# Strassen's seven products for two of three chunks of the dense experts' first product

**Profiler page.** The page is one execution under the profiler, slowest core; times in us unless marked ns, Lnnn a source line. Parts: engine busy times, 40 slices in busy tenths (PEclk is TensorE's granted clock), DMA queues, the critical chain, the costliest instruction groups (busy, mean ns, idle before and its releaser), DMA issues.

```text
span 1265.9 us, 21708 instructions
## 1 busy us (share of the span) xinstructions
PE 1211.7 (96%) x7971; PEld 1168.6 (92%) x7972; DVE 519.3 (41%) x899; ACT 404.6 (32%) x818; POOL 137.5 (11%) x133
## 2 busy tenths in 40 slices
PE   8989669999999799999999999999999999999998
PEld 7878558999899699999999999999999999999998
DVE  8999653443344333341242243134334224224312
ACT  5767324544445331231131132123223113113211
POOL 4566112222222100000000000000000000000000
PEclk9999879999999989999999999999999999999999
DMA  6886322443344250011011011011002001300001
GB/s 234 283 246 229 109 81 94 143 152 122 116 170 138 96 198 19 20 63 38 1 50 50 0 50 50 0 51 51 1 1 88 13 1 50 124 0 0 19 19 37
DMA packets 51358, 101.43 MB, mean 80 GB/s; under 512 B 7312, under 2 KB 32912, under 8 KB 51296
## 3 DMA queue, kind: packets, MB, share of 16 engines
q1 hardware_dynamic: 42688, 82.71, 19.5%
q0 software_dynamic: 3520, 10.82, 2.5%
q10 hardware_dynamic: 5088, 7.08, 1.6%
HBM read 85.85 MB, written 14.75 MB: 79 GB/s over the span
## 4 chain that ended last, share of the span: by engine, by line
PE 87%; DVE 8%; issue 3%; DMA 1%; ACT 0%; DVEq 0%; POOL 0%; ACTq 0%; SPq 0%; POOLq 0%
PE bank L775 11%; PE bank L776 11%; PE bank L777 11%; PE bank L790 11%; PE bank L792 11%; PE bank L791 11%; PE bank L684 3%; PE bank L686 3%; PE bank L685 3%; PE bank L696 3%; PE bank L698 3%; PE bank L697 3%; DVE suf L1072 2%; PE bank L707 2%; DVE scores L1093 1%
## 5 line engine op out<-in xcount | busy, mean ns | idle before, releaser
L1011 ACT ACTIVATE act_hi<-bank 128x384 fp32r<-128x384 f32 x256 | 126.0, 492 | 576.0 <-PE bank L777 576.0
L775 PE MATMUL bank<-xt_hi,w_hi 128*128 128x384 f32 x768 | 259.4, 338 | 3.2 <-DVE xt_lo L1465 3.2
L776 PE MATMUL bank<-xt_lo,w_hi 128*128 128x384 f32 x768 | 259.0, 337 | 0.0
L777 PE MATMUL bank<-xt_hi,w_lo 128*128 128x384 f32 x768 | 258.9, 337 | 0.0
L790 PE MATMUL bank<-w_hi,act_hi 128*128 128x384 f32 x768 | 258.7, 337 | 0.0
L792 PE MATMUL bank<-w_hi,act_lo 128*128 128x384 f32 x768 | 258.2, 336 | 0.0
L791 PE MATMUL bank<-w_lo,act_hi 128*128 128x384 f32 x768 | 258.1, 336 | 0.0
L1492 DVE SCALAR_TENSOR_TENSOR act_lo<-bank,act_hi 128x384 fp32r<-128x384 f32 x256 | 142.4, 556 | 175.0 <-ACT act_hi L1011 175.0
L775 PEld LDWEIGHTS bank<-xt_hi,w_hi 128*128 128x128 f32 x768 | 145.4, 189 | 3.8 <-issue 3.8
L776 PEld LDWEIGHTS bank<-xt_lo,w_hi 128*128 128x128 f32 x768 | 145.4, 189 | 0.0
L777 PEld LDWEIGHTS bank<-xt_hi,w_lo 128*128 128x128 f32 x768 | 145.3, 189 | 0.0
(11 more groups left out here) (189 smaller groups left out, 1350.8 us busy)
## 6 DMA issues: line engine op xcount, KB each, us to landing
inputs<-qka SPq DMA_DIRECT2D x24, 512.0 KB, 4.5
w_raw<-w1b SPq DMA_DIRECT2D x8, 1536.0 KB, 6.5
w_raw<-w2b SPq DMA_DIRECT2D x8, 1536.0 KB, 7.0
w_raw<-w1a SPq DMA_DIRECT2D x7, 1536.0 KB, 7.3
w_raw<-w2a SPq DMA_DIRECT2D x7, 1536.0 KB, 6.6
inputs<-gated SPq DMA_DIRECT2D x24, 256.5 KB, 2.9
vin<-v SPq DMA_DIRECT2D x24, 256.0 KB, 4.8
x_rows<-x_sb ACTq DMA_DIRECT2D x24, 192.0 KB, 3.1
```

The lines of the kernel that those rows point to most:

```text
L775: pe.matmul(o[:, 0:BLK], w1_hi[:, k, w], xt_hi[:, k, cols], start=(k == 0), stop=False)
L776: pe.matmul(o[:, 0:BLK], w1_hi[:, k, w], xt_lo[:, k, cols], start=False, stop=False)
L777: last = pe.matmul(o[:, 0:BLK], w1_lo[:, k, w], xt_hi[:, k, cols], start=False, stop=(k == KT - 1))
L1011: act.activation(act_hi[:, f, :], d_h[f % BANKS][:, 0:BLK], ACT.Relu).then_inc(dh_hi, 1)
```

**Starting point.**

| | us |
|---|---|
| median of 3 runs | 1267.75 (1263.97 to 1268.72) |
| the profiled execution, its own time | 1267.65 |
| its span | 1265.9 |
| TensorE matmul (PE) busy | 1211.7 (96%) |
| TensorE weight load (PEld) busy | 1168.6 (92%) |
| VectorE (DVE) busy | 519.3 (41%) |
| ScalarE (ACT) busy | 404.6 (32%) |
| the dense layer's six matmul lines, busy together | 1552 of overlapping records, 768 matmuls each |

**Computes.**

```python
def _moe2_ref(x, domain_probs, w1, w2) -> np.ndarray:   # x [3072, 384]
    N, D = x.shape
    E = w1.shape[0]                                      # 4; w1 [4, 384, 1024], w2 [4, 1024, 384]
    p = domain_probs / (domain_probs.sum(-1, keepdims=True) + 1e-09)
    out = np.zeros((N, D), dtype=np.float32)
    for e in range(E):
        h = np.maximum(x @ w1[e], 0.0)
        out += p[:, e:e + 1] * (h @ w2[e])
    return out.astype(np.float32)
```

**Change tried.** The first product of the dense experts is made for blocks of 512 tokens, in three groups of 1024 tokens instead of two halves of 1536. For the first two of the three model chunks, a block of four feature tiles by 512 tokens is a pair of 2x2 block products, made by Strassen's scheme (the form with 7 products and 15 additions): seven products instead of eight, each with 256 columns. The four sums of the weights and the four of the rows are made by VectorE and then split in high and low parts, like the blocks that are used as they are. Three sums of results are taken through a copy by ScalarE and two additions by VectorE; the others come from accumulation in a bank. The third model chunk is added to each of the four results as before, also with 256 columns. A step ("quad") of four feature tiles has four pieces of first product, and between them come four pieces of the second product of the step before it, each of 4 token tiles by 3 matmuls of 384 columns. The weights are loaded and split 12 times (3 groups by 4 experts) instead of 8. The rows of the next group are transposed during the passes of this one. The loops of ScalarE and VectorE are written out.

Core of the diff (PE, then ScalarE, then VectorE):

```diff
 GATE_MIN, GATE_MAX = 0.7, 1.25
-BLK = 384
-HALVES = 2
-HT = NT // HALVES
-HB = HT * P // BLK
+BLK = 512
 SUB = BLK // P
+GROUPS = 3
+GT = NT // GROUPS
+NB = GT // SUB
+PASSES = GROUPS * E2
+HALF = BLK // 2
+QUADS = FT // 4
+QP = PASSES * NB * QUADS // PASSES
+LAST = PASSES * QP
+OPS, SUMS, PIECES = 7, 4, 5
...
         late = ExitStack()
+        sums = sb(late, "sums", [P, SUMS, HALF])
+        seven = sb(late, "seven", [P, BLK])
+        more_hi = sb(late, "more_hi", [P, 4 * P + FF], F32R)
+        more_lo = sb(late, "more_lo", [P, 4 * P + FF], F32R)
         act_hi = sb(late, "act_hi", [P, FT, BLK], F32R)
         act_lo = sb(late, "act_lo", [P, FT, BLK], F32R)
-        xt_hi = sb(late, "xt_hi", [P, KT, HT * P], F32R)
-        xt_lo = sb(late, "xt_lo", [P, KT, HT * P], F32R)
-        rows_in = [sb(late, f"rows_in{t}", [P, SUB, MODEL]) for t in range(HB)]
-        acc = sb(late, "acc", [P, NT, MODEL])
+        xs_hi = [sb(late, f"xs_hi{b}", [P, OPS, HALF], F32R) for b in range(NB)]
+        xs_lo = [sb(late, f"xs_lo{b}", [P, OPS, HALF], F32R) for b in range(NB)]
...
+        def w1_op(w, more, i):
+            return w[:, i * 4 * P:(i + 1) * 4 * P] if i < OPS - 1 else more[:, 0:4 * P]
+        def w1_third(more):
+            return more[:, 4 * P:4 * P + FF]
...
+        def w1_pieces(w, more, j):
+            both = slice(2 * j * P, (2 * j + 2) * P)
+            by_op = w[:, 0:KT * FF].rearrange("p (i q) -> p i q", i=OPS - 1)
+            return (by_op[:, 0:2, both].rearrange("p i (a c) -> p i a c", c=P),
+                    by_op[:, 2, both].rearrange("p (a c) -> p a c", c=P),
+                    w1_third(more)[:, 4 * j * P:(4 * j + 4) * P],
+                    by_op[:, 3:6, both],
+                    w1_op(w, more, OPS - 1)[:, both])
+        def w1_sources(j):
+            return (w1_in[:, 0:2, 2 * j:2 * j + 2, 0, :], w1_in[:, 1, 2 * j:2 * j + 2, 1, :],
+                    w1_raw[:, 2, 4 * j * P:(4 * j + 4) * P], sums[:, 0:3, :], sums[:, 3, :])
...
         PICKS = 4
+        sum_turns = [("w1", 0, 0), ("x", 0, 0)]
+        for p in range(PASSES):
+            g, e = divmod(p, E2)
+            sum_turns += [("w1", p, 1)]
+            sum_turns += [("x", g, 1)] * (e == 0) + [("x", g + 1, 0)] * (e == E2 - 1 and g < GROUPS - 1)
+            sum_turns += [("w1", p + 1, 0)] * (p < PASSES - 1)
...
+            def weights(p):
+                sp.wait_ge(w1_split, E1 + p)
+                sp.dma_start(w1_raw[:, :, :], w1b[p % E2].rearrange("(k p) f -> p k f", p=P)).then_inc(w1_loaded, 16)
+                sp.wait_ge(w2_split, E1 + p)
+                sp.dma_start(w2_raw[:, :, :], w2b[p % E2].rearrange("(g p) n -> p g n", p=P)).then_inc(w2_loaded, 16)
...
+            def turn_rows_of(o, i, loads):
+                pe.wait_ge(rows_loaded[i], loads * 16)
+                for k in range(KT):
+                    last = pe.transpose(o[:, k * P:(k + 1) * P], row_tiles[:, i, k * P:(k + 1) * P], ident[:, :])
+                last.then_inc(rows_turned, 1)
+            def three(o, hi, lo, x_hi, x_lo, first):
+                pe.matmul(o, hi, x_hi, start=first, stop=False, skip_group_check=True)
+                pe.matmul(o, hi, x_lo, start=False, stop=False, skip_group_check=True)
+                return pe.matmul(o, lo, x_hi, start=False, stop=True, skip_group_check=True)
+            def product(o, i, b, j, first=False):
+                for h in range(2):
+                    w = slice((2 * j + h) * P, (2 * j + h + 1) * P)
+                    last = three(o[:, h * HALF:(h + 1) * HALF], w1_op(w_hi, more_hi, i)[:, w],
+                                 w1_op(w_lo, more_lo, i)[:, w], xs_hi[b][:, i, :], xs_lo[b][:, i, :], first and h == 0)
+                return last
+            def third(o, b, j, r, t):
+                cols = slice(t * HALF, (t + 1) * HALF)
+                for h in range(2):
+                    w = slice((2 * (2 * j + h) + r) * P, (2 * (2 * j + h) + r + 1) * P)
+                    last = three(o[:, h * HALF:(h + 1) * HALF], w1_third(more_hi)[:, w], w1_third(more_lo)[:, w],
+                                 xc_hi[b][:, cols], xc_lo[b][:, cols], False)
+                return last
+            def down_part(f, s):
+                r = slice(s * P, (s + 1) * P)
+                return three(d_y[s][:, 0:MODEL], act_hi[:, f, r], act_lo[:, f, r], w2_hi[:, f, :], w2_lo[:, f, :], f == 0)
+            def quads(g, e, n, b, j, tile=None, copies=None, begin=False):
+                p = g * E2 + e
+                at, half = n, 1 - j
+                block_before = p * NB + b - half
+                def second(i):
+                    if begin:
+                        pe.wait_ge(raw_copied, SUB)
+                        turn_rows_of(d_y[i], SUB + i, 1)
+                        return
+                    f = half * 4 + i
+                    if i == 0:
+                        pe.wait_ge(act_low, at * 4)
+                        pe.wait_ge(w2_ops, 2 * (p - (1 if b == 0 and j == 0 else 0)) + half + 1)
+                    for s in range(SUB):
+                        if f == 0:
+                            pe.wait_ge(dy_used, block_before * SUB + (s + 1))
+                        last = down_part(f, s)
+                        if f == FT - 1:
+                            last.then_inc(dy_ready, 1)
+                def x_done(piece):
+                    if begin:
+                        pe.wait_ge(x_ops, piece)
+                if b == 0:
+                    pe.wait_ge(w1_ops, 2 * p + j + 1)
+                if j == 0 and not begin:
+                    pe.wait_ge(x_ops, (NB * g + b) * PIECES + PIECES)
+                if not begin:
+                    pe.wait_ge(act_low, at * 4 - 1)
+                x_done(1)
+                product(d_one, 0, b, j, True).then_inc(one_ready, 1)
+                if copies is not None:
+                    pe.wait_ge(raw_copied, copies)
+                x_done(2)
+                product(d_seven, 6, b, j, True).then_inc(seven_ready, 1)
+                second(0)
+                pe.wait_ge(one_copied, at + 1)
+                product(d_one, 5, b, j).then_inc(sum_ready, 1)
+                product(d_first, 1, b, j)
+                x_done(3)
+                third(d_first, b, j, 0, 0).then_inc(part_ready, 1)
+                second(1)
+                pe.wait_ge(sum_copied, at * 2 + 1)
+                product(d_one, 4, b, j).then_inc(sum_ready, 1)
+                x_done(PIECES)
+                product(d_cross, 2, b, j)
+                third(d_cross, b, j, 1, 0).then_inc(part_ready, 1)
+                second(2)
+                pe.wait_ge(sum_copied, at * 2 + 2)
+                product(d_one, 3, b, j)
+                third(d_one, b, j, 0, 1).then_inc(part_ready, 1)
+                third(d_first, b, j, 1, 1).then_inc(part_ready, 1)
+                if tile is not None:
+                    turn_rows_of(d_seven, tile, g + 2)
+                second(3)
+            def expert(g, e, turn, final=False):
+                n = (g * E2 + e) * QP
+                if turn:
+                    quads(g, e, n + 1, 0, 1, tile=2 * e)
+                    quads(g, e, n + 2, 1, 0, tile=2 * e + 1, copies=GT + 1 + (g * GT + 2 * e))
+                    quads(g, e, n + 3, 1, 1, copies=GT + 2 + (g * GT + 2 * e))
+                else:
+                    quads(g, e, n + 1, 0, 1)
+                    quads(g, e, n + 2, 1, 0)
+                    quads(g, e, n + 3, 1, 1)
+                if final:
+                    pe.wait_ge(act_low, LAST * 4)
+                    pe.wait_ge(w2_ops, 2 * PASSES)
+                    for s in range(SUB):
+                        for f in range(FT // 2, FT):
+                            last = down_part(f, s)
+                        last.then_inc(dy_ready, 1)
+                elif turn and e == E2 - 1:
+                    quads(g + 1, 0, n + 4, 0, 0)
+                else:
+                    quads(g, e + 1, n + 4, 0, 0)
+            for seeded in (d_first, d_cross):
+                pe.matmul(seeded[:, :], w2_hi[:, 0, 0:P], w_hi[:, KT * FF:KT * FF + BLK], start=True, stop=True)
+            for i in range(SUB):
+                turn_rows_of(d_y[i], i, 1)
+            quads(0, 0, 0, 0, 0, begin=True)
+            with pe.Fori(0, GROUPS - 1) as g:
+                for e in range(E2):
+                    expert(g, e, True)
+            with pe.Fori(0, E2 - 1) as e:
+                expert(GROUPS - 1, e, False)
+            expert(GROUPS - 1, E2 - 1, False, final=True)
...
+            def first_high(p, j):
+                act.wait_ge(w1_loaded, 16 * (E1 + 1 + p))
+                places, sources = w1_pieces(w_hi, more_hi, j), w1_sources(j)
+                for i in range(PIECES):
+                    if i == 3:
+                        act.wait_ge(sums_ready, made("w1", p, j))
+                    act.copy(places[i], sources[i]).then_inc(w1_ops_hi, 1)
...
+            def quads(n):
+                p, q = divmod(n, QP)
+                g, e = divmod(p, E2)
```

(272 more changed lines are left out.)

90 lines of the change are left out of this document (15 added, 75 removed).

**After the run.** Run time went down by 1.3%.

| | before | after |
|---|---|---|
| median, us | 1267.39 (4 runs) | 1250.26 (4 runs, 1249.13 to 1252.06) |
| ratio | | 0.9873, 95% interval 0.9854 to 0.9891 |
| span of the profiled execution, us | 1265.9 | 1250.3 |
| PE busy, us | 1211.7 | 1192.0 |
| DVE busy, us | 519.3 | 669.2 |

A forecast was written before the change was run, and what follows sets the result against it. TensorE's matmul time was taken as the limit. From 1267.8 us: 32 less for removed matmul time, 8 more for the first step, 3 more for VectorE waits, 3 less for the middle gap, giving 1244 us, likely 1231 to 1268.

The forecast's parts named there:

- Removed matmul time: First product: 2304 matmuls of 384 columns (399 us) become 3168 of 256 at 0.116 us (367 us), 32 us less.
- the second product was not unchanged: Second product of the dense stage: the forecast took it as unchanged, with no term in the sum.
- The way to a slower kernel: First product's 256-column matmuls, taken at 0.116 us each; a kernel slower by over 0.5% had a chance of 0.13.
- The first step: Start of the stage: row sums and splits come before, no second product hides the exchange; about 8 us more, low clock.
- Waits for VectorE in the other steps: 48 steps of 16 us, VectorE needing roughly 9 to 11 us each, 2.1 us hiding each exchange: 3 us more.
- The gap in the middle: Middle of the stage: the gap goes since the next group's rows are turned earlier; 3 us less.

**Why the prediction was right.**

**The main cause.** One of eight products of 256 columns is left out, on a TensorE that is busy without a break. With that product made again, all else as in the change, the kernel took 1285 us, by the ratios 36 us more, and 1.6% above the kernel before. The organisation around the seven products costs about 20 us by itself; the product gains 36, and 16 to 17 us remain. The forecast was 1244 us with a range of 1231 to 1268; 1250.3 was measured. The path was right (TensorE's matmul time), and so was the sign of each term but the one for VectorE's waits, which came out at nothing; that the sum came within 6 us owes something to luck, since 10 us too much of removed matmul time and 2 us too little for the first step were met by 3 us of waits that didn't come and by 2 us saved at transposes and at the end, for which the forecast had no term.

**Removed matmul time, forecast 32 us: mis-sized, 22 us.** This is the term that was off. The forecast took the same cost a column for 256 columns as for 384 (0.116 us a matmul). After the change the starts are 0.1166 us apart for products with weights in the old buffer, but 0.1190 for the third chunk and 0.1199 for the seventh product, whose weights lie in the new buffer `more`: 373 us for 3168 matmuls instead of 367. And the second product was not unchanged: its 2304 matmuls start 0.1751 us apart instead of 0.1735, 4 us. A run of the old kernel with blocks of 256 tokens separates this: with 0.1167 us for 256 columns and 0.1735 for 384 it took 4.4 us more than the old kernel. So the width by itself accounts for about 2 of the 10 us (3 against 0.1156 us, the unrounded rate). Another 4 us are the third chunk and the seventh product. The last 4 us are the matmuls of 384 columns: the first seven in a piece, behind 256 columns, take 0.174 to 0.179 us, and there are four such pieces in each step. With the second product in one piece a step, the changed kernel had 0.1737 us again. The contention of busier ScalarE and VectorE is not needed for any of it, since steps with little and with much work of VectorE take the same 16.18 to 16.19 us. Why the matmuls with weights in `more` are slower was not tried and stays open. The seventh product reads its rows from the same buffer `xs` as the first and follows it without a break, at 0.120 us a matmul, which speaks for the weights' buffer, but shows nothing.

**The way to a slower kernel, narrow matmuls that start further apart: in part so.** The forecast put the 256 columns at 0.116 us a matmul, and the starts are 0.1166 to 0.1199 us apart. By an estimate from the forecast's own terms, 399 us before and 8 us against, spread over 3168 matmuls, the gain is gone at 0.123 us. The old kernel with 128 columns started a matmul every 0.1116 us, nearly twice the cost a column. 256 columns stand 4 to 8% above that, so they still pay; blocks of 128 tokens took 1705.7 us in their one run. That the load of the weights keeps 128 columns at 0.1116 us is not shown, since no run changes the load alone.

**The first step, forecast 8 us: 9.8 us, for another reason than the forecast gave.** The first matmul comes 2.2 us later behind the first transposes, since the sums of the rows and their splits come first, and the first step takes 15.4 us for 7.8 us of matmuls at a mean clock of 0.83. The forecast expected TensorE to wait at the exchanges of results, with no second product to hide them. It didn't: the transposes of the other rows stood there, and from 450.3 to 461.6 us no wait is listed. Of the 7.6 us, 4.1 are one wait at the end of the step, about 2 the low clock and 1.3 the twelve transposes. By the trace the wait is one of order: ScalarE's second Relu stands behind its copy of a tile of rows that TensorE turns last in the step. Whether another order gives these 4 us back was not tried.

**Waits for VectorE in the other steps, forecast 3 us: none.** Behind the low clock of the start, and but for the one jump back told below, all steps without a transposed tile take 16.18 or 16.19 us, those in which VectorE has only the six passes for the results and those in which it accumulates, makes sums and splits weights alike. VectorE is busy for 8.2 to 8.4 us a step on average, where the forecast had 9 to 11. The interleaving does that: with all of a step's second product behind its first, the kernel took 1314 us in its one run, and TensorE waited 38 us for the additions of `seven` in 39 longer waits alone.

**The gap in the middle, forecast 3 us less: 2.3 us less, by another route.** The forecast put the whole gap down to the turning of rows. That part did go, with a wait of 2.0 us for the rows' low parts. But 1.7 us of the old gap stood at the jump back of TensorE's loop over the halves, and the new loop over the groups goes back once too: TensorE stands for 2.8 us there, with 1.8 us more lost at the low clock. With the loop written out the two steps took 4.6 us less and the kernel 1245.9 us, a ratio of 0.9847 to the kernel before, against 0.9873 with the loop.

**What to carry to other kernels.**

The fast matrix scheme paid here only through the columns that it took away from TensorE, so first ask how wide its matmuls become: here a column costs 0.46 ns at 256 and 0.87 ns at 128. The additions were free here because other matmuls, 2.1 us of them, stand behind each exchange. Count what surrounds the scheme as well: of the 36 us that one product in eight was worth, about 20 went, above all to slower matmuls and to the first step. And look at the first pass of such a pipeline by itself: there TensorE waited 4.1 us, by the trace because of the order of ScalarE's program.

**What the runs showed of the hardware.**

- The time from one fp32r matmul to the next, each with a weight load (the changed kernel has 8838 records of loads beside 8837 of matmuls), at a granted clock of 1.00: 0.1116 us for 128 columns, 0.1166 to 0.120 for 256, 0.1735 for 384, 0.234 for 512. At a granted clock of 0.50, 256 columns took 0.213 us (ten steps from 450.91 to 453.04 us in the changed kernel).
- A loop of TensorE with 16 steps of 66 and 48 matmuls in its body stood 2.8 us at its one jump back. Behind it the granted clock was low for a while (0.81 from 729 to 738 us); without the jump it was 1.00 in the same window. In the kernel before, TensorE stood 1.7 us at the jump back of its loop over the halves.
- With the second product not interleaved, the granted clock fell behind 7 of 11 waits of 1.9 us between matmuls and stayed at 1.00 behind the others, in one and the same run.
- Behind matmuls of 256 columns, in the changed kernel the first three steps of 384 take 0.179, 0.178 and 0.175 us on average, the next four 0.174 to 0.176, then they are 0.1733; in the old kernel with 256 columns only the first, 0.175 us, stands out. The step from the last of 384 to the first of 256 takes 0.1775 us in both.
